# Two feed-forward layers as seven block products per step, their split weights kept in HBM

## The chip, the cores and the metric

The kernel runs on one core of one Trainium2 chip. The metric is the device time of one execution in microseconds (us); a smaller number is better. Engines are named as in the profile: PE (TensorE matmul), PEld (TensorE weight load), DVE (VectorE), ACT (ScalarE), POOL (GpSimd), SP (SyncE, which here issues nearly all DMAs).

## What is computed

Attention with exponential features, then two feed-forward layers on its output. All inputs and the output are fp32.

```python
# attention: q, k, v of (4, 8, 576, 64), w_phi (64, 128)
proj = x @ w_phi; proj -= max(abs(proj), axis=-1)
phi  = concat([exp(proj), exp(-proj)])
kv   = phi(k).T @ v;  z = phi(k).sum(seq)
x    = (phi(q) @ kv) / (phi(q) @ z + 1e-6)          # -> 2304 tokens x 512
# layer 1: w_in 512 x 2048, w_out 2048 x 512
h = x @ w_in;  x = where(h > 0, h, exp(min(h, 0)) - 1) @ w_out
# layer 2: the same sizes
h = x @ w_in;  out = (h * clip(h + 3, 0, 6) / 6) @ w_out
```

## The kernel before

**Split products.** A product of two fp32 matrices is made of three matmuls on the type fp32r: each operand is split in a high half (a copy rounded to fp32r) and a low half (the operand less its high half), and low x high, high x low and high x high are added up in PSUM.

**Attention.** It goes over 16 pairs of heads, in a loop written for all engines; PE runs projections, key-value products, transposes and numerators. Beside it, in pairs 1 to 12, SP loads one 512 KB slot of weights per pair into `w_stage` (`load_slot`, L207), ACT writes its high half (`split_slot_hi`, L333) and POOL its low half (`split_slot_lo`, L263). A slot holds 128 of the 2048 columns of `w_in` and the same 128 rows of `w_out`.

**Feed-forward.** The tokens are cut in 6 chunks of 384 (`n_chunks`), the 2048 hidden columns in 16 tiles of 128 (`ff_tiles`). For each layer, chunk and tile, `up` (L668) issues 12 matmuls of 384 columns into one of four PSUM banks `h_ps`: 4 blocks of the 512 inputs, 3 matmuls each. DVE and ACT make the activation of it (`chunk_steps`, L366 and L516), ACT the high half `g_hi` (L385), POOL the low half `g_lo` (`lo_tile`, L286). `down` (L695) then issues 12 matmuls of 384 columns that add the tile to the four output banks `out_ps`. `feed_forward` (L714) sets the order on PE: up runs `H_LAG` = 2 tiles ahead of down. So both layers are 2 x 6 x 16 = 192 tiles of 24 matmuls.

**Weights.** All 16 slots of a layer stay in SBUF in both halves (`w_hi_a`, `w_lo_a`, `w_hi_b`, `w_lo_b`); the last 4 of the first layer are split during chunk 0, the slots of the second layer in chunks 5 and 6 (`late_slot_of`, L179), on ACT (L392) and DVE (`split_late_slot`, L507). In these stages nothing but the slots' loads and the stores of finished chunks (`sp`, L225 to L244) is on SP's queue.

**Inputs of a chunk.** ACT and DVE split the chunk of activations `xT` into `x_hi`, `x_lo` (`chunk_hi`, `chunk_lo`); ACT and DVE move two finished output banks each back to `xT` (`keep_out`).

Of the kernel before, what the change touches and what calls it, by code (L numbers as in the profile page):

```python
# [7 lines left out]
F32 = mybir.dt.float32  # L8


F32R = mybir.dt.float32r
# [4 lines left out]
P = 128  # L16
# [4 lines left out]
H_LAG = 2  # L21
H_BANKS = 4
G_BUFS = 4
ATTN_SLOTS = 12
# [7 lines left out]
def build(nc, qk, v, w_phi, w_slots, out):  # L32
# [5 lines left out]
    n_slots = w_slots.shape[0]  # L38
    d_model, n_tok = out.shape
    k_tiles = d_model // P  # L40
    ff_tiles = n_slots // 2
    chunk = 384
    n_chunks = n_tok // chunk
    kv_cols = head_dim + ONES_COLS
    slot_cols = 2 * d_model
    late_slots = ff_tiles - ATTN_SLOTS
    assert n_pairs * seq == n_tok * k_tiles and n_chunks * chunk == n_tok
    last_pair = n_pairs - 1

    with ExitStack() as ctx:  # L50
# [10 lines left out]

        w_hi_a = sb("w_hi_a", [P, ATTN_SLOTS, slot_cols], F32R)
        w_lo_a = sb("w_lo_a", [P, ATTN_SLOTS, slot_cols], F32R)
        xT = sb("xT", [P, k_tiles * n_tok])
        x_hi = sb("x_hi", [P, k_tiles, chunk], F32R)
        x_lo = sb("x_lo", [P, k_tiles, chunk], F32R)
        w_stage = sb("w_stage", [P, 2, slot_cols])
# [3 lines left out]
        with ExitStack() as phase:  # L71
# [8 lines left out]
            ident = sb("ident", [P, P])  # L80
            w_twice = sb("w_twice", [P, feat])
            w_bd_hi = sb("w_bd_hi", [P, 2 * feat], F32R)
            w_bd_lo = sb("w_bd_lo", [P, 2 * feat], F32R)
            u = sb("u", [S_TILE, s_tiles * 2, feat])
            row_max = sb("row_max", [S_TILE, 2, s_tiles * 2])
            qT_phi = sb("qT_phi", [P, 2, 2, seq_pad])
            kv = sb("kv", [P, 2, 2, kv_cols])
# [22 lines left out]
        w_in0 = sem("w_in0")  # L110
        w_in1 = sem("w_in1")
# [42 lines left out]

        out_ok = sem("out_ok")
# [13 lines left out]
        def x_cols(k, c):  # L169

            return xT[:, bass.ds(c * chunk + k * n_tok, chunk)]

        def loaded(s):

            if s % 2:
                return w_in1, 16 * ((s - ATTN_SLOTS + 1) // 2)
            return w_in0, 16 * (ATTN_SLOTS + (s - ATTN_SLOTS) // 2 + 1)

        def late_slot_of(g, j):  # L179

# [10 lines left out]
        def _(sp):  # L191
# [23 lines left out]
            load_slot(0)  # L215
            with sp.Fori(2, ATTN_SLOTS + 1) as p:
                load_qk(p)
                load_v(p)
                sp.wait_ge(w_lo_attn, p - 1)
                load_slot(p - 1)  # L220
            with sp.Fori(ATTN_SLOTS + 1, n_pairs) as p:
                load_qk(p)
                load_v(p)
            sp.wait_ge(w_lo_attn, ATTN_SLOTS)
            for s in range(ATTN_SLOTS, n_slots):  # L225
                if used(s - ATTN_SLOTS - 1):
# [12 lines left out]
            for i in range(2):
                sp.wait_ge(out_act, 2 * (2 * n_chunks - 1) + i + 1)  # L240
                sp.dma_start(out_v[:, i, last], xT_v[:, i, last]).then_inc(stored, 16)
                sp.wait_ge(out_dve, 2 * (2 * n_chunks - 1) + i + 1)
                sp.dma_start(out_v[:, 2 + i, last], xT_v[:, 2 + i, last]).then_inc(stored, 16)
            sp.wait_ge(stored, 16 * (n_chunks - 1 + 4))  # L244
# [3 lines left out]
        def _(pool):  # L248
# [14 lines left out]
            def split_slot_lo(s):  # L263
                pool.wait_ge(w_hi_attn, s + 1)
                nc.gpsimd.tensor_tensor(w_lo_a[:, bass.ds(s, 1), :], w_stage[:, 0:1, :],
                                        w_hi_a[:, bass.ds(s, 1), :].bitcast(F32), ALU.subtract
                                        ).then_inc(w_lo_attn, 1)
# [3 lines left out]
            with pool.Fori(1, ATTN_SLOTS + 1) as p:  # L271
                split_lo(p + 1, 0)
                split_slot_lo(p - 1)
                split_lo(p + 1, 1)
            with pool.Fori(ATTN_SLOTS + 1, last_pair) as p:
                split_lo(p + 1, 0)
                split_lo(p + 1, 1)


            for k in range(k_tiles):  # L280
                pool.wait_ge(x_hi_ok, k + 1)
                nc.gpsimd.tensor_tensor(x_lo[:, k, :], x_cols(k, 0), x_hi[:, k, :].bitcast(F32),
                                        ALU.subtract).then_inc(x_lo_ok, 1)


            def lo_tile(t, j):  # L286
                pool.wait_ge(g_hi_ok, t + 1)
                nc.gpsimd.tensor_tensor(g_lo[:, j % G_BUFS, :], g_buf[:, j % 2, :],  # L288
                                        g_hi[:, j % G_BUFS, :].bitcast(F32), ALU.subtract
                                        ).then_inc(g_lo_ok, 1)  # L290
            with pool.Fori(0, 2 * n_chunks) as g:
                for j in range(ff_tiles):
                    lo_tile(g * ff_tiles + j, j)
# [3 lines left out]
        def _(act):  # L297
# [35 lines left out]
            def split_slot_hi(s):  # L333
                act.wait_ge(w_in0, (s + 1) * 16)
                nc.scalar.activation(w_hi_a[:, bass.ds(s, 1), :], w_stage[:, 0:1, :], ACT.Copy
                                     ).then_inc(w_hi_attn, 1)
# [3 lines left out]
            with act.Fori(1, ATTN_SLOTS + 1) as p:  # L340
                q_features(p - 1, 1)
                k_features(p)
                keep_xT(p - 1)
                split_slot_hi(p - 1)
                q_features(p, 0)
            with act.Fori(ATTN_SLOTS + 1, n_pairs) as p:
# [6 lines left out]
            def chunk_hi(layer, g):  # L353

                c = g - layer * n_chunks
                act.wait_ge(h_ok, g * ff_tiles)
                if layer == 1:
                    act.wait_ge(out_act, 2 * (c + 1))
                    act.wait_ge(out_dve, 2 * (c + 1))
                for k in range(k_tiles):  # L360
                    nc.scalar.activation(x_hi[:, k, :], x_cols(k, c), ACT.Copy).then_inc(x_hi_ok, 1)

            def keep_out(g, c):

                for k in range(2):
                    act.wait_ge(out_ok, g * (k_tiles - 1) + k + 1)  # L366
                    nc.scalar.activation(x_cols(k, c), out_ps[:, k, 0:chunk], ACT.Copy).then_inc(out_act, 1)

# [411 lines left out]
```

## Time and profile before

| | |
|---|---|
| runs, median of 3 (lowest to highest) | 1034.82 us (1034.69 to 1036.31) |
| profiled execution: span from its first to its last instruction | 1032.9 us |
| what the median has beyond that span | 1.9 us |
| PE busy | 1026.4 us, 99% |
| DVE, ACT, POOL busy | 379.9, 360.4, 270.6 us |
| HBM read, written | 31.03, 4.72 MB |

The profile page gives busy shares and the chain of work that ended last; matmuls are pipelined, so PE's pace is read from the distance of starts and not from the duration of one. The table's span is the profiled execution's own time; the runs are timed from outside and come out 1.9 us longer.

### The profile page before, as it was taken

The numbers are of one execution on the slowest core, as the hardware profiler recorded it, in microseconds if no ns is written. First come the engines' busy times: TensorE is split into PE (matmuls) and PEld (weight loads), VectorE is DVE, ScalarE is ACT, GpSimd is POOL, SyncE is SP. The second block draws the span as 40 slices with busy tenths as digits, with TensorE's granted clock in tenths as the row PEclk, the third lists the DMA queues.
The fourth block names the chain that finished last, engine by engine and source line by source line (L and its number), as shares of the span: only waits on it lengthen the run. The fifth ranks groups of instructions, "written<-read, shape, count | busy, mean of one in ns | idle before, by whom it ended". The sixth has DMA issues, their size and how long they took to land.

```text
span 1032.9 us, 17295 instructions
## 1 busy us (share of the span) xinstructions
PE 1026.4 (99%) x6642; PEld 1025.5 (99%) x6642; DVE 379.9 (37%) x599; ACT 360.4 (35%) x645; POOL 270.6 (26%) x247
## 2 busy tenths in 40 slices
PE   8999999999999999999999999999999999999998
PEld 8999999999999999999999999999999999999998
DVE  5777777754232332322423455121121121211211
ACT  2454445434232322322323445233232332322322
POOL 1444333222222222222222222212222222222221
PEclk9999999999999999999999999999999999999999
DMA  3333333212000000000000232000000000000000
GB/s 89 93 104 106 106 109 109 69 53 82 1 1 1 1 0 0 0 0 0 0 0 0 81 122 82 1 1 32 1 30 0 0 30 0 30 0 0 30 0 30
DMA packets 31303, 36.05 MB, mean 35 GB/s; under 512 B 19889, under 2 KB 23089, under 8 KB 31281
## 3 DMA queue, kind: packets, MB, share of 16 engines
q1 hardware_dynamic: 31120, 35.69, 10.9%
q8 instruction: 14, 0.23, 0.1%
q10 hardware_dynamic: 160, 0.07, 0.0%
q14 instruction: 9, 0.07, 0.0%
HBM read 31.03 MB, written 4.72 MB: 35 GB/s over the span
## 4 chain that ended last, share of the span: by engine, by line
PE 99%; DVE 0%; DMA 0%; ACTq 0%; issue 0%
PE h_ps L690 39%; PE out_ps L708 39%; PE kv_ps L614 7%; PE num_ps L639 6%; PE proj_ps L589 6%; PE qT_ps L626 2%; PE qT_ps L649 1%; DMA w_twice<-w_phi 0%; DVE u L454 0%; DVE row_max L446 0%; DVE xT L505 0%; DVE w_bd_lo L549 0%; ACTq L299 0%; DVE w_bd_hi L545 0%
## 5 line engine op out<-in xcount | busy, mean ns | idle before, releaser
L288 POOL TENSOR_TENSOR g_lo<-g_buf,g_hi 128x384 fp32r<-128x384 f32 x192 | 194.4, 1013 | 617.3 <-ACT g_hi L385 617.3
L708 PE MATMUL out_ps<-g_lo,w_hi_a 128*128 128x384 f32 x576 | 193.6, 336 | 0.0
L708 PE MATMUL out_ps<-g_hi,w_hi_a 128*128 128x384 f32 x576 | 193.5, 336 | 0.0
L708 PE MATMUL out_ps<-g_hi,w_lo_a 128*128 128x384 f32 x576 | 193.4, 336 | 0.0
L690 PE MATMUL h_ps<-x_lo,w_hi_a 128*128 128x384 f32 x576 | 193.3, 336 | 0.0
L690 PE MATMUL h_ps<-x_hi,w_lo_a 128*128 128x384 f32 x576 | 193.2, 335 | 0.0
L690 PE MATMUL h_ps<-x_hi,w_hi_a 128*128 128x384 f32 x576 | 192.6, 334 | 0.0
L537 DVE SCALAR_TENSOR_TENSOR g_buf<-t_buf,h_ps 128x384 f32<-128x384 f32 x96 | 53.2, 554 | 302.1 <-ACT t_buf L380 302.1
L385 ACT ACTIVATE g_hi<-g_buf 128x384 fp32r<-128x384 f32 x192 | 101.0, 526 | 131.7 <-DVE g_buf L530 68.4
L524 DVE TENSOR_SCALAR t_buf<-h_ps 128x384 f32<-128x384 f32 x96 | 53.5, 558 | 199.2 <-PE h_ps L690 199.2
L380 ACT ACTIVATE t_buf<-h_ps,half_col 128x384 f32<-128x384 f32 x96 | 55.8, 582 | 203.0 <-PE h_ps L690 202.4
L375 ACT ACTIVATE t_buf<-t_buf 128x384 f32<-128x384 f32 x96 | 50.4, 525 | 191.8 <-DVE t_buf L524 191.8
L708 PEld LDWEIGHTS out_ps<-g_hi,w_hi_a 128*128 128x128 f32 x576 | 108.2, 188 | 0.0
L708 PEld LDWEIGHTS out_ps<-g_hi,w_lo_a 128*128 128x128 f32 x576 | 108.2, 188 | 0.0
L690 PEld LDWEIGHTS h_ps<-x_lo,w_hi_a 128*128 128x128 f32 x576 | 108.2, 188 | 0.0
L690 PEld LDWEIGHTS h_ps<-x_hi,w_lo_a 128*128 128x128 f32 x576 | 108.2, 188 | 0.0
L690 PEld LDWEIGHTS h_ps<-x_hi,w_hi_a 128*128 128x128 f32 x576 | 108.1, 188 | 0.0
L708 PEld LDWEIGHTS out_ps<-g_lo,w_hi_a 128*128 128x128 f32 x576 | 108.0, 188 | 0.0
L260 POOL TENSOR_TENSOR qk_lo<-qk_raw,qk_hi 128x576 fp32r<-128x576 f32 x30 | 42.5, 1418 | 131.9 <-DVE qk_hi L431 131.9
L614 PE MATMUL kv_ps<-v_ones,k_phi 116*128 116x96 f32 x640 | 73.8, 275 | 0.0
L614 PEld LDWEIGHTS kv_ps<-v_ones,k_phi 116*128 116x128 f32 x640 | 72.7, 192 | 0.0
L530 DVE SCALAR_TENSOR_TENSOR g_buf<-t_buf,h_ps 128x384 f32<-128x384 f32 x96 | 53.2, 554 | 49.2 <-ACT t_buf L375 49.2
(68 smaller groups left out, 1457.1 us busy)
## 6 DMA issues: line engine op xcount, KB each, us to landing
w_stage<-w_slots SPq DMA_DIRECT2D x32, 512.0 KB, 3.3
qk_raw<-qk SPq DMA_DIRECT2D x32, 288.0 KB, 4.2
v_ones<-v SPq DMA_DIRECT2D x32, 145.0 KB
out<-xT SPq DMA_DIRECT2D x5, 768.0 KB, 3.5
out<-xT SPq DMA_DIRECT2D x4, 192.0 KB, 2.0
w_twice<-w_phi ACTq DMA_DIRECT2D x2, 32.0 KB, 3.4
```

The costliest lines, as they stand in the source:

```text
L288: nc.gpsimd.tensor_tensor(g_lo[:, j % G_BUFS, :], g_buf[:, j % 2, :], g_hi[:, j % G_BUFS, :].bitcast(F32), ALU.subtract).then_inc(g_lo_ok, 1)
L375: nc.scalar.activation(tile, tile, ACT.Exp).then_inc(t_ok, 1)
L380: nc.scalar.activation(tile, h_ps[:, j % H_BANKS, 0:chunk], ACT.Relu, bias=half_col[:, 0:1], scale=1.0 / 6.0).then_inc(t_ok, 1)
L385: nc.scalar.activation(g_hi[:, j % G_BUFS, :], g_buf[:, j % 2, :], ACT.Copy).then_inc(g_hi_ok, 1)
L524: nc.vector.tensor_scalar(tile, h, 0.0, None, ALU.min).then_inc(clip_ok, 1)
L530: nc.vector.scalar_tensor_tensor(out=g_buf[:, j % 2, :], in0=tile, scalar=-1.0, in1=h, op0=ALU.add, op1=ALU.max).then_inc(g_ok, 1)
L537: nc.vector.scalar_tensor_tensor(out=g_buf[:, j % 2, :], in0=tile, scalar=1.0, in1=h, op0=ALU.min, op1=ALU.mult).then_inc(g_ok, 1)
L589: last = nc.tensor.matmul(out_tile, a, b, start=(i == 0), stop=(i == n - 1))
L614: last = nc.tensor.matmul(kv_ps[:, at:at + kv_cols], k_phi[:, h, t, sign, :], v_ones[:, h, t, :], start=(t == 0), stop=(t == s_tiles - 1))
L639: last = nc.tensor.matmul(num_ps[0:S_TILE, h, t * kv_cols:(t + 1) * kv_cols], qT_phi[:, h, sign, t * S_TILE:(t + 1) * S_TILE], kv[:, h, si ...
L690: last = nc.tensor.matmul(h_ps[:, j % H_BANKS, 0:chunk], a[:, cols], b[:, k, :], start=(i == 0), stop=(i == 3 * k_tiles - 1))
L708: last = nc.tensor.matmul(out_ps[:, k, 0:chunk], a[:, cols], b[:, j % G_BUFS, :], start=(j == 0 and i == 0), stop=(j == ff_tiles - 1 and i ...
```

## The change

**Seven products.** The feed-forward goes over 3 blocks of 768 tokens, and within each over 8 pairs of hidden tiles: 2 x 3 x 8 = 48 steps `q`. The up product of a step, a 2 x 2 by 2 x 2 block product (two halves of 256 inputs, two hidden tiles, two halves of 384 tokens), is computed from 7 block products instead of 8, each with 2 x 3 = 6 matmuls of 384 columns (`multiply`). It needs sums and differences of blocks of weights (`w_sums`) and of activations (`x_sums`), and both halves of 7 operands on either side. The products accumulate in two PSUM banks `up_ps`; on the way ACT copies bank 0 out three times (`tap`) and a fourth time at its end (`keep_c21`), and DVE adds taps to bank 1 (`keep_c11`, `keep_c22`, `keep_c12`).

**Down.** `down(q, k)` issues 2 x 3 matmul pairs of 512 and 256 columns (or 256 and 512), since 768 fp32 columns straddle PSUM banks; down runs `LAG` = 2 steps behind up, one of its four parts between products.

**Weights.** A two-slot ring `w_ring` holds the split operands of two steps, `d_ring` those of `w_out`. The first 8 steps of a layer are "fresh" (steps 0 to 7 and 24 to 31): SP loads the raw weights (512 KB of `w_up`, 512 KB of `w_down` into a single buffer `d_raw`), ACT and DVE split them (POOL for steps 0 and 1, in attention), and SP writes the split operands to HBM: 1792 KB `up_split` (`spill_up`) and 1024 KB `down_split` (`spill_down`). The other 32 steps load those back (`load_up`, `load_down`).

**Activations.** Low halves of the operands T3, T4, B22 are made on POOL, the others on DVE; those of block 0 all on POOL, in attention pairs 8 to 13. `g_lo` stays on POOL, now 1536 columns per step.

The diff, cut to what the steps of the prediction use:

```diff
+        @block.sync
...
+            def load_raw_down(q):
+                if q == 0:
+                    sp.wait_ge(qk_lo_ok, 2 * n_pairs)
+                else:
+                    sp.wait_ge(d_lo_ok, st.tile(q))
+                sp.dma_start(d_raw[:, :, :].rearrange("p a b -> p (a b)"), w_down[st.tile(q), :, :]
+                             ).then_inc(d_in, 16)
+            def spill_up(q):
+                sp.wait_ge(*w_low_ok(q, 1))
+                sp.dma_start(up_split[st.tile(q), :, :], w_ring[:, q % 2, :, :].rearrange("p a b -> p (a b)").bitcast(F32)
+                             ).then_inc(w_spilled[q % 2], 16)
...
+            for q in range(st.total + LAG):
+                if st.fresh(q + 2):
+                    load_raw_up(q + 2)
+                if st.fresh(q):
+                    load_raw_down(q)
...
+                if st.fresh(q):
+                    spill_up(q)
+                if st.fresh(q - 1):
+                    spill_down(q - 1)
+                if q + 2 < st.total and not st.fresh(q + 2):
+                    load_up(q + 2)
+                if q < st.total and not st.fresh(q):
+                    load_down(q)
...
+        @block.scalar
...
+            def w_split(q, n):
+                if n == 0:
+                    act.wait_ge(w_in[q % 2], 16 * (st.tile(q) // 2 + 1))
+                    if q >= 2:
+                        act.wait_ge(prod_ok, PRODS * (q - 2) + 2)
+                    if st.fresh(q - 2):
+                        act.wait_ge(w_spilled[q % 2], 16 * st.spills(q - 2))
...
+            for q in range(1, st.total + 1):
...
+                gate(q - 1)
+                if real:
+                    tap(q, 0)
+                if st.fresh(q + 1):
+                    w_split(q + 1, 1)
...
+                g_split(q - 1)
...
+                if st.fresh(q - 1):
+                    d_split(q - 1)
...
+                    tap(q, 1)
+                if st.fresh(q + 2):
+                    w_split(q + 2, 0)
...
+                    tap(q, 2)
...
+                    keep_c21(q)
...
+        @block.vector
...
+                activate(q - 1)
+                if real:
+                    keep_c11(q)
...
+                if st.fresh(q + 1):
+                    w_low(q + 1, 1)
+                if st.fresh(q - 1):
+                    d_low(q - 1)
...
+                if st.fresh(q + 2):
+                    w_sums(q + 2)
+                if i == ff_pairs - 2 and x + 1 < LAYERS * n_blocks:
+                    x_sums(x + 1)
+                if real:
+                    keep_c22(q)
+                if st.fresh(q + 2):
+                    w_low(q + 2, 0)
...
+                    keep_c12(q)
+                if q < st.per_layer:
+                    clip(q)
...
+        @block.tensor
...
+                    up_first(q)
+                    up_second(q)
+                    if late:
+                        down(q - LAG, 0)
+                    up_sixth(q)
+                    up_fifth(q)
+                    if late:
+                        down(q - LAG, 1)
+                    up_seventh(q)
+                    if late:
+                        down(q - LAG, 2)
+                    up_fourth(q)
+                    up_third(q)
+                    if late:
+                        down(q - LAG, 3)
```

On PE `up_sixth`, `up_seventh` and `up_fourth` wait for taps 0, 1 and 2 of their step, `up_fifth` and `up_third` for `keep_c11` and `keep_c22`, `up_first` for `keep_c21` and `up_second` for `keep_c12` of the step before. `w_split(q, 0)` writes the operands A11, A12 (512 columns), `w_split(q, 1)` the other five (1280).

Two places in the order of instructions. SP, around the first two fresh steps. Before, it has the late slots alone here (`w_stage` is their buffer):

```order
L228 DMA w_stage<-w_slots 128x1024 [waits w_lo_attn]
L228 DMA w_stage<-w_slots 128x1024
L228 DMA w_stage<-w_slots 128x1024 [waits w_lo_late] x18
L235 ISA [waits out_dve,out_act]
L235 DMA out<-xT 128x4x384
```

After, from step 1 on (`w_raw`, `d_raw` raw weights; `up_split`, `down_split` the copies in HBM):

```order
L298 DMA w_raw<-w_up 128x1024 [waits w_lo_pool]
L306 DMA d_raw<-w_down 128x1024 [waits d_lo_ok]
L311 DMA up_split<-w_ring 128x3584 [waits w_lo_pool]
L316 DMA down_split<-d_ring 128x2048 [waits d_lo_ok]
L298 DMA w_raw<-w_up 128x1024 [waits w_lo_dve]
L306 DMA d_raw<-w_down 128x1024 [waits d_lo_ok]
L311 DMA up_split<-w_ring 128x3584 [waits w_lo_dve]
```

Each spill of `up_split` now stands behind a load of `d_raw`, which waits for the subtraction that frees that buffer.

ACT, in a tile of chunk 0 before (`t_buf` the activation, `w_hi_b` a late slot's high half):

```order
L375 ACTIVATE t_buf<-t_buf 128x384 [waits clip_ok]
L385 ACTIVATE g_hi<-g_buf 128x384 [waits g_ok]
L392 ACTIVATE w_hi_b<-w_stage 128x1024 [waits w_in0]
L375 ACTIVATE t_buf<-t_buf 128x384 [waits clip_ok]
L385 ACTIVATE g_hi<-g_buf 128x384 [waits g_ok]
L392 ACTIVATE w_hi_b<-w_stage 128x1024 [waits w_in1]
```

ACT, in step 1 after (`t_up` activation, `taps` copies of bank 0, `w_ring` and `d_ring` high halves of weights):

```order
L552 ACTIVATE t_up<-t_up 128x1536 [waits clip_ok,pads_ok]
L571 ACTIVATE taps<-up_ps 128x384 [waits sum_ok,prod_ok]
L537 ACTIVATE w_ring<-w_raw 128x1280 [waits prod_ok,w_sum_dve]
L564 ACTIVATE g_hi<-t_up 128x1536 [waits g_ok]
L546 ACTIVATE d_ring<-d_raw 128x1024 [waits d_in]
L571 ACTIVATE taps<-up_ps 128x384 [waits sum_ok,prod_ok]
L537 ACTIVATE w_ring<-w_raw 128x512 [waits w_spilled1,prod_ok,w_in1]
L571 ACTIVATE taps<-up_ps 128x384 [waits sum_ok,prod_ok]
L577 ACTIVATE h_up<-up_ps 128x384 [waits g_ok,prod_ok]
```

The split of the 512 columns, which waits for a spill to have landed (`w_spilled1`), stands between the second and the third tap.

## Rows read from the trace of the kernel before

**Rows 1.** Page, parts 1 and 2: busy times, granted clock, DMA by fortieths of the span.
```profile
PE 1026.4 (99%) x6642; PEld 1025.5 (99%) x6642; DVE 379.9 (37%) x599; ACT 360.4 (35%) x645; POOL 270.6 (26%) x247
PEclk9999999999999999999999999999999999999999
DMA  3333333212000000000000232000000000000000
```
**Rows 2.** Windows: us, busy us (x instructions) by engine, granted clock, DMA share, GB/s.
```profile
40.00:260.00 220.00, 220.00 (x1921) 219.93 (x1921) 148.48 (x205) 101.57 (x171) 75.00 (x49) 1.00 0.30 91
400.00:600.00 200.00, 200.00 (x1152) 200.00 (x1151) 70.07 (x120) 63.75 (x120) 48.33 (x48) 1.00 0.04 13
```
**Rows 3.** Timeline, one tile's hand-over: start us, duration us, engine, line, operation.
```profile
271.82 0.33 PE L690 MATMUL h_ps<-x_hi,w_hi_a 128*128 128x384 f32 x1
271.99 0.34 PE L708 MATMUL out_ps<-g_hi,w_lo_a 128*128 128x384 f32 x1
272.19 0.56 DVE L524 TENSOR_SCALAR t_buf<-h_ps 128x384 f32<-128x384 f32 x1 [2.46 <-PE h_ps L690]
272.78 0.53 ACT L375 ACTIVATE t_buf<-t_buf 128x384 f32<-128x384 f32 x1 [2.49 <-DVE t_buf L524]
```
**Rows 4.** Timeline, matmuls of 256 columns, first at the start, then 6 us later.
```profile
6.51 0.41 PE L589 MATMUL proj_ps<-w_bd_lo,qk_hi 128*116 128x256 f32 x1
6.72 0.41 PE L589 MATMUL proj_ps<-w_bd_hi,qk_hi 128*116 128x256 f32 x1
...
13.20 0.28 PE L589 MATMUL proj_ps<-w_bd_hi,qk_hi 128*116 128x256 f32 x1
13.32 0.28 PE L589 MATMUL proj_ps<-w_bd_hi,qk_lo 128*116 128x256 f32 x1
```
**Rows 5.** Groups by line and shape: busy us, mean ns of one, idle us before.
```profile
L589 PEld LDWEIGHTS proj_ps<-w_bd_hi,qk_hi 128*116 128x116 f32 x160 | 29.3, 183 | 0.0
L385 ACT ACTIVATE g_hi<-g_buf 128x384 fp32r<-128x384 f32 x192 | 101.0, 526 | 131.7 <-DVE g_buf L530 68.4 <-DVE g_buf L537 63.3
L392 ACT ACTIVATE w_hi_a<-w_stage 128x1024 fp32r<-128x1024 f32 x12 | 12.5, 1044 | 0.0
L367 ACT ACTIVATE xT<-out_ps 128x384 f32 x18 | 8.9, 492 | 10.3 <-PE out_ps L708 10.1
L512 DVE TENSOR_TENSOR w_lo_a<-w_stage,w_hi_a 128x1024 fp32r<-128x1024 f32 x12 | 14.6, 1216 | 0.0
L436 DVE CAST qk_hi<-qk_raw 128x576 fp32r<-128x576 f32 x2 | 0.9, 460 | 1.3 <-DMA qk_raw<-qk 1.3
L288 POOL TENSOR_TENSOR g_lo<-g_buf,g_hi 128x384 fp32r<-128x384 f32 x192 | 194.4, 1013 | 617.3 <-ACT g_hi L385 617.3
L265 POOL TENSOR_TENSOR w_lo_a<-w_stage,w_hi_a 128x1024 f32 x12 | 28.2, 2351 | 4.6 <-ACT w_hi_a L335 4.5
```
**Rows 6.** One line, L495 on DVE (ns min/median/max), and the timeline around its first start.
```profile
L495 DVE TENSOR_TENSOR x_lo<-xT,x_hi x44: 543/547/1070, 291.7 to 960.5; 128x384 fp32r<-128x384 f32 x44
...
291.25 1.01 POOL L288 TENSOR_TENSOR g_lo<-g_buf,g_hi 128x384 fp32r<-128x384 f32 x1 [3.19 <-ACT g_hi L385]
291.74 1.41 DVE L495 TENSOR_TENSOR x_lo<-xT,x_hi 128x384 fp32r<-128x384 f32 x2 [1.12 <-ACT x_hi L361]
```
**Rows 7.** Page, part 6, DMA issues: count, KB each, median us from issue to landing.
```profile
w_stage<-w_slots SPq DMA_DIRECT2D x32, 512.0 KB, 3.3
out<-xT SPq DMA_DIRECT2D x5, 768.0 KB, 3.5
out<-xT SPq DMA_DIRECT2D x4, 192.0 KB, 2.0
```
**Rows 8.** The end: PE's last matmul (timeline), and two windows after it, columns as in rows 2.
```profile
1029.10 0.34 PE L708 MATMUL out_ps<-g_hi,w_hi_b 128*128 128x384 f32 x1
...
1030.50:1031.50 1.00, 0.00 (x0) 0.00 (x0) 0.00 (x0) 0.00 (x0) 0.00 (x0) 1.00 1.02 366
1031.50:1032.90 1.40, 0.00 (x0) 0.00 (x0) 0.00 (x0) 0.00 (x0) 0.00 (x0) 0.58 0.39 138
```

More of the change, by code:

```diff
@@ L20, with __init__, fresh, tile @@
 WARM_UP = 10
[L21 to L24, printed above, removed]
+A_COLS = 2 * P
+HALF = 384
+BANK = 512
+N_OPS = 7
+N_RAW = 4
+A11, A12, A22, S1, S2, S3, S4 = range(N_OPS)
+B11, B21, T2, T1, T3, T4, B22 = range(N_OPS)
+PRODS, TAPS, SUMS = 7, 4, 3
+LAYERS = 2
+LAG = 2
+X_PREP = 8
 def used(count):
     return not isinstance(count, int) or count > 0
-def build(nc, qk, v, w_phi, w_slots, out):
+class Steps:
+    def __init__(self, n_blocks, pairs):
+        self.n_blocks, self.pairs = n_blocks, pairs
+        self.per_layer = n_blocks * pairs
+        self.total = LAYERS * self.per_layer
+    def fresh(self, q):
+        return 0 <= q < self.total and q % self.per_layer < self.pairs
+    def tile(self, q):
+        return q // self.per_layer * self.pairs + q % self.pairs
+    def fresh_step(self, q):
+        return q // self.per_layer * self.per_layer + q % self.pairs
+    def spills(self, q):
+        return sum(self.fresh(n) for n in range(q % 2, q + 1, 2))
+    def loads(self, q):
+        return sum(not self.fresh(n) for n in range(q % 2, q + 1, 2))
+    def block(self, q):
+        return q // self.pairs
+    def operands(self, x):
+        if x == 0:
+            return (B11, B21, B22, T2, T1, T3, T4)
+        return (B11, B21, T2, T1, T3, T4, B22)
+    def on_pool(self, x, k):
+        return x == 0 or k in (T3, T4, B22)
+    def split(self, x, k):
+        return x * N_OPS + self.operands(x).index(k) + 1
+    def low(self, x, k):
+        mine = self.on_pool(x, k)
+        n = sum(self.on_pool(y, j) == mine for y in range(x) for j in self.operands(y))
+        upto = self.operands(x)[:self.operands(x).index(k) + 1]
+        return n + sum(self.on_pool(x, j) == mine for j in upto)
+def build(nc, qk, v, w_phi, w_up, w_down, up_split, down_split, out):
     n_pairs, _, _, seq = qk.shape
@@ new lines, in g_split, with tap @@
+            def g_split(q):
+                act.wait_ge(g_ok, q + 1)
+                if q >= 2:
+                    act.wait_ge(down_ok, k_tiles * (q - 1))
+                nc.scalar.activation(g_hi[:, q % 2, :, :], t_up[:, :, :], ACT.Copy).then_inc(g_hi_ok, 1)
+            def tap(q, n):
+                act.wait_ge(prod_ok, PRODS * q + (1, 3, 5)[n])
+                if q > 0:
+                    act.wait_ge(sum_ok, SUMS * (q - 1) + (1, 3, 2)[n])
+                nc.scalar.activation(taps[:, n, :], up_ps[:, 0, 0:HALF], ACT.Copy).then_inc(tap_ok, 1)
@@ L714, in feed_forward, with wait_low, multiply @@
-            def feed_forward(g, ahead=0):
-                for j in range(ahead, H_LAG):
-                    up(g, j)
-                for j in range(ff_tiles):
-                    if j + H_LAG < ff_tiles:
-                        up(g, j + H_LAG)
-                    down(g, j)
+            def wait_low(x, k):
+                pe.wait_ge(xo_lo_pool if st.on_pool(x, k) else xo_lo_dve, st.low(x, k))
+            def multiply(q, bank, a, b, first=True):
+                m = 0
+                for k in range(2):
+                    cols = slice(a * A_COLS + k * P, a * A_COLS + (k + 1) * P)
+                    for s, o in ((1, xo_hi), (0, xo_lo), (0, xo_hi)):
+                        last = nc.tensor.matmul(up_ps[:, bank, 0:HALF], w_ring[:, q % 2, s, cols], o[:, b, k, :],
+                                                start=(first and m == 0), stop=(m == 5), skip_group_check=True)
+                        m += 1
+                last.then_inc(prod_ok, 1)
@@ new lines, in up_first, with up_second @@
+            def up_first(q):
+                if st.fresh(q):
+                    pe.wait_ge(*w_low_ok(q, 0))
+                else:
+                    pe.wait_ge(w_loaded[q % 2], 16 * st.loads(q))
+                wait_low(st.block(q), B11)
+                if q > 0:
+                    pe.wait_ge(tap_ok, TAPS * q)
+                multiply(q, 0, A11, B11)
+            def up_second(q):
+                wait_low(st.block(q), B21)
+                if q > 0:
+                    pe.wait_ge(sum_ok, SUMS * q)
+                multiply(q, 1, A12, B21)
```

723 lines of the change are left out of this document (444 added, 279 removed).

## The prediction

> **What bounds the kernel now.** Read the page's busy shares first: PE 99%, no other engine above 37%, and the granted clock in its top digit throughout [rows 1]. Then the windows: in the feed-forward PE issues 1152 matmuls of 384 columns in 200 us, 0.1736 us each [rows 2], and never waits. So every matmul taken away is worth 0.1736 us, as long as nothing else makes PE wait. Third, the hand-over between engines: the last matmul of a product issues from 271.82 to 271.99, DVE starts on its bank at 272.19, ACT 0.03 us after DVE has ended [rows 3]. I count 0.2 us from PE's issue to the reader and 0.05 us for the other hand-overs.
>
> **Matmuls.** Up goes from 192 x 12 = 2304 matmuls of 384 columns to 48 x 7 x 6 = 2016. The 288 that go are worth 288 x 0.1736 = **-50.0 us**. Down keeps its columns, as 1152 pairs of 512 and 256. Matmuls of 256 columns start 0.12 us apart at full clock [rows 4]; on the line through 256 and 384 columns one of 512 takes 0.23, the pair 0.35, as two of 384 do now: 0. Should a weight load not hide behind 256 columns, a pair would cost up to 0.07 us more, 79 us in all; but loads of 183 ns do hide behind matmuls 0.12 us apart [rows 4, 5], so that end is excluded. A step is then 42 + 48 matmuls, 90 x 0.1736 = 15.6 us of PE.
>
> **Attention.** Twelve slot splits (2.35 us on POOL, 1.04 on ACT [rows 5]) leave the pairs; block 0's operands and the weights of two steps come, in pairs 8 to 13. At some 2.1 ns per column on POOL this puts up to 8 us more into one pair's 13.6 us, on an engine that was busy for 75 of 220 us [rows 2]: 0, at most +5 if a split of a head pair comes late.
>
> **One fresh step, followed on all engines.** Durations come from [rows 5, 6]: ACT 526 ns at 384 columns and 1044 at 1024, so 0.63 at 512, 1.25 at 1280, 1.46 at 1536; DVE with two operands from SBUF 547 ns and 1216, so 1.48 at 1280 and 1.75 at 1536; POOL 1013 and 2351, so 3.42 at 1536. A bank's tap is 0.49, DVE's reading of a bank 0.56. `clip` is DVE's half-rate form if it goes like the cast (460 ns for 576 columns), 0.96, else 1.75; I take 0.96, since both read one operand from SBUF. Let 0 be the issue of the last up matmul of step q-1. PE's own places are then: down 3 until 2.1, first 3.1, second 4.2, down 0 6.25, sixth 7.3, fifth 8.3, down 1 10.4, seventh 11.5, down 2 13.5, fourth 14.6, third 15.6.
>
> DVE `keep_c12` ends at 0.76, `clip` at 1.75; ACT `gate` at 3.25, tap 0 at 3.8 (needed at 6.25: hidden), `w_split(q+1, 1)` at 5.1; DVE `activate` at 5.05, `keep_c11` at 5.6 (needed at 7.3: hidden), `w_low(q+1, 1)` at 7.1; ACT `g_split` at 6.6, `d_split` at 7.7, tap 1 at 8.2 (needed at 10.4: hidden). POOL could start `g_low` at 6.7 and DVE `d_low(q-1)` at 7.75.
>
> Here the two meet. DVE's 384-column subtraction takes 547 ns in the middle and 1070 at most; the one that started at 291.74, while POOL ran until 292.26, was such a long one: 292.26 + 0.55 is 291.74 + 1.07 [rows 6]. So it waited for POOL's whole instruction. By the Trainium skill (SBUF — State Buffer, "Who interferes with whom") a DVE instruction with two SBUF inputs and a GpSimd instruction that reads SBUF exclude each other, and the one that starts second waits to the end; these rows agree. I take the wait: `g_low` runs from 7.2 to 10.6, `d_low` from 10.6 to 11.85. (Without it `d_low` would end at 8.95, 2.9 us earlier.)
>
> Only now can SP go on. It stands at `load_raw_down(q)`, which needs `d_raw` free, and `spill_up(q)` is behind it on SP's queue. At 11.9 the 512 KB load is issued; such a one lands after 3.3 us [rows 7], at 15.2. The 1.835 MB of the spill follow in the DMA queue. Its rate is in no row: two stores of 192 and 768 KB differ by 1.5 us, 393 GB/s [rows 7], full DMA engines moved 366 GB/s [rows 8], and in attention 91 GB/s at a share of 0.30, 303 GB/s [rows 2]. I take 366, since those were stores on busy engines: 5.0 us (4.7 to 6.1), landed at **20.2**. The Trainium skill (DMA: Bandwidth & Descriptors, "Anatomy of one DMA") gives 2.0 us plus bytes over 436 GB/s, 5.4 us for both together in place of the 5.0 and 1.4 us of data here plus the fixed part, so 7.4 in place of 8.3 us; the sum would be 9 us lower by it.
>
> ACT has been waiting since 8.2 in `w_split(q+2, 0)`, because the ring's slot may not be overwritten before its spill has landed, and tap 2 is queued behind it. The split ends at 20.85, the tap at 21.4. PE has been ready for the fourth product since 13.5: 7.9 us idle. DVE's `keep_c22` fits beside the fourth product. At full clock fourth and third would end at 23.5.
>
> **The clock.** After PE's last matmul (issued until 1029.27) the granted clock fell: a mean of 0.58 over 1031.5 to 1032.9 means half clock from 1031.72 on, 2.45 us after it [rows 8]. And PE's first projections ran 0.21 us apart, at 6.5 us, where 6 us later it is 0.12 [rows 4]: after a pause it starts at 1.2 GHz and keeps it for several us. So an idle time of 7.9 us should end at 1.2 GHz, and the two products that end the step take 4.2 us in place of 2.1. I take the whole 2.1 (bounds 0 and 2.1); what runs slowly after it is covered by the next wait. The step is **25.6 us** long. In the second layer `clip` is gone and everything comes 0.5 us earlier: 25.1.
>
> **How many steps.** The wait for a spill of the step itself hits steps 1 to 5 and 25 to 29 (steps 0 and 24 issue theirs early, steps 6, 7, 30, 31 split no weights two steps ahead). Steps 1 to 5 have 7.3, 13.5 and 3 x 15.6 us of PE work, 67.7 together; they take 5 x 25.6 = 128.0: **+60.3**. Steps 25 to 29: 5 x (25.1 - 15.6) = **+47.4**.
>
> **The hand-overs between layers.** In step 22 the raw load of step 24 queues behind reloads of 1792 and 1024 KB (7.9 us at 366 GB/s) and lands some 11 us into the step; DVE then has 4 weight sums (1.7) and 4 activation sums (3.8) ahead of `keep_c22`, which ends near 17 where 14.6 is needed: 2.5 late. Steps 23 and 24 wait in the same way by 2 to 4 us (24 for its own late spill), and in steps 6 and 7 sums and low halves of the next block stand ahead of `keep_c22`, 2 us each. I put **+13** for all five (0 to 25). In the other steps the reload of 2.88 MB takes 7.9 us of 15.6: hidden; if it is not, the third rival. The end gets +0.7: the last stores hold 384 KB in place of 192.
>
> **Sum**, against the profiled execution: 1032.9 - 50.0 + 60.3 + 47.4 + 13 + 0.7 = 1104.3; with the 1.9 us that the median of the runs has beyond that span, **1106 us**, 7% slower.
>
> **Rivals.**
> - *No wait* (faster). If the spill lands by 12.4, split and tap end by 13.5 and PE never waits: 1034.8 - 50.0 + 0.7 + some 5 = **990 us**. For it: no engine is near its limit, DVE has 9.5 us of work in a fresh step of 15.6, ACT 7.8 (the durations above, with 1.7 for the weight sums). Against it: with no blocking at all the landing comes at 17.3, and even twice the DMA rate would not bring that to 12.4. It needs an order of events that I have misread. 0.06.
> - *The wait, but milder.* Without POOL's blocking (on rows of one kind of subtraction) 10 x 2.9 = 29 us go: **1077**. Without the slow clock 10 x 2.1 go: **1085**. Without both, 1056. The spacing after a pause and the long subtraction speak against it, the small number of rows for it. 0.22.
> - *DMA becomes the bound.* A reload step needs 2.88 MB in 15.6 us, 185 GB/s. At 150 GB/s it would take 19.2 us: 32 steps by 3.6, and the spills another 7 us in ten steps: about **1290 us**. The 366 GB/s of [rows 8] are against it; somewhat slower rows of 14 KB would give 1135 to 1160. 0.08.
> - *As forecast*, 1090 to 1135: 0.64.
>
> **Range.** 1070 to 1135 holds the forecast with the bounds of spill rate (-3 to +12), hand-overs (-13 to +12) and clock, and most of the milder case; it leaves out some 0.19. A measurement of this kernel tells 0.2% (2 us) from no change. Slower is all but the first rival: 0.93; faster 0.06; the same 0.01.
>
> **What would show it.** In the waits of the changed kernel: ACT at the 512-column write of `w_ring` waiting for DMA about 12 us, ten times; PE waiting for tap 2 some 8 us, ten times; a granted clock below 1 in just these steps, around 230 to 350 and in the first third of layer 2, and 1.00 in the reload steps, which take 15.6 us each. Weights' subtraction of 1024 columns on DVE above 1.22 us shows the blocking. I am wrong if step 2 to 5 take 16 us, if spills are issued before the raw loads' wait, or if reload steps wait for DMA.

## The result, and the profile after

The changed kernel takes **1112.41 us** (median of 4 runs, 1110.93 to 1113.43), the kernel before 1035.13 beside it (4 runs): a ratio of 1.075, interval 1.0734 to 1.0766. Forecast: 1106, range 1070 to 1135. The profiled execution spans 1109.9 us at a mean granted clock of 0.955.

The page, parts 1 and 2, the rows that answer to [rows 1]:
```profile
PE 1012.0 (91%) x6354; PEld 951.5 (86%) x6354; DVE 511.9 (46%) x588; ACT 410.9 (37%) x554; POOL 279.0 (25%) x125
...
PE   8999999985666999999999896677799999999998
...
PEclk9999999997888999999999999888899999999999
DMA  3222222404444474554455344343367644545432
```
PE has 288 matmuls less, and two dips where it was flat before, each of about five slices of 28 us, with the clock down in four of each. They are the fresh steps of the two layers. The waits (engine, line, waited for: us in total, times, longest) name the chain:
```profile
DVE h_up L824 <- ACT taps L571: 248.9, 40, 9.5
...
ACT w_ring L537 <- DMA up_split<-w_ring: 125.8, 11, 13.0
...
PE up_ps L1004 <- ACT taps L571: 84.2, 13, 11.4
```
ACT stands 11 times at the 512-column write of `w_ring` until the store has landed: 11.5 to 13.0 us in each of steps 1 to 5 and 25 to 29, and 6.5 us in step 24. PE stands behind ACT's tap for 84 us. Read in step 2, from the timelines of the five engines put in order of time (start us, duration us):
```profile
269.15 3.77 POOL L458 TENSOR_TENSOR g_lo<-t_up,g_hi 128x1536 fp32r<-128x1536 f32 x1 [21.67 <-ACT g_hi L564]
270.05 3.94 DVE L792 TENSOR_TENSOR d_ring<-d_raw,d_ring 128x1024 fp32r<-128x1024 f32 x1 [0.51 <-ACT d_ring L546]
274.02 0.33 SPq L306 DMA_DIRECT2D d_raw<-w_down  x1
274.40 0.43 SPq L311 DMA_DIRECT2D up_split<-w_ring  x1
...
282.50 0.63 ACT L537 ACTIVATE w_ring<-w_raw 128x512 fp32r<-128x512 f32 x1 [12.11 <-DMA up_split<-w_ring]
283.03 0.47 ACT L571 ACTIVATE taps<-up_ps 128x384 f32<-128x384 f32 x1
283.65 0.66 PE L1004 MATMUL up_ps<-xo_hi,w_ring 128*128 128x384 f32 x1 [8.81 <-ACT taps L571]
284.11 0.52 PE L1004 MATMUL up_ps<-xo_lo,w_ring 128*128 128x384 f32 x1
284.43 0.84 PE L1004 MATMUL up_ps<-xo_hi,w_ring 128*128 128x384 f32 x2
```
DVE's `d_low` starts while POOL runs and ends 1.07 us after it; only then SP issues the raw load and the store behind it; 8.0 us after its issue the store has landed, ACT splits and taps, and PE goes on after a pause of 8.8 us, at 0.32 us per matmul instead of 0.174. The windows of the same step and of a step with reloads (columns as in [rows 2]):
```profile
268.00:274.50 6.50, 6.50 (x37) 5.75 (x37) 5.99 (x5) 2.39 (x3) 3.77 (x1) 1.00 0.00 0
...
276.00:283.00 7.00, 0.00 (x0) 0.00 (x0) 0.00 (x0) 0.50 (x1) 0.00 (x0) 0.58 0.99 399
283.00:287.50 4.50, 3.85 (x12) 3.88 (x13) 1.16 (x2) 1.00 (x3) 0.00 (x0) 0.51 0.49 191
287.50:290.00 2.50, 2.50 (x17) 2.25 (x16) 1.51 (x2) 0.64 (x1) 0.00 (x0) 1.00 0.02 7
440.00:456.00 16.00, 16.00 (x94) 14.85 (x93) 4.57 (x6) 4.95 (x6) 3.50 (x1) 1.00 0.48 181
```
While the DMA engines move 399 GB/s, the store for the most part, no engine computes until ACT's split; while PE computed (268 to 274.5) they did nothing. The two follow each other where they could lie side by side. In the reload step PE never stops.

The account by steps, from one start of `keep_c12` (DVE, line 829) to the next (the forecast of the last but one row is what its other terms leave of the 1104.3):

| steps | measured, us | forecast, us |
|---|---|---|
| 1 to 5 | 126.1 | 128.0 |
| 25 to 29 | 127.4 | 125.5 |
| 6, 7, 22, 23, 24 | 89.7 | 91.1 |
| the 32 others | 506.4 | 500.0 (32 x 15.62) |
| all ahead of step 1 and behind step 47 | 260.2 | 259.7 |
| span | 1109.9 | 1104.3 |

### The profile page after: what moved, and what is told of

It reads as the page before. It is cut to its first block, busy times and chain, and to the rows that moved or that the text cites. A ratio compares the mean times of both kernels' runs of the same rounds, so it can differ in the third digit from the quotient of the medians.

```text
span 1109.9 us, 15813 instructions
## 1 busy us (share of the span) xinstructions
PE 1012.0 (91%) x6354; PEld 951.5 (86%) x6354; DVE 511.9 (46%) x588; ACT 410.9 (37%) x554; POOL 279.0 (25%) x125
## 4 chain that ended last, share of the span: by engine, by line
PE 76%; DMA 10%; DVE 7%; ACT 4%; issue 3%; SPq 0%; ACTq 0%; DVEq 0%
PE out_ps L1030 29%; PE up_ps L1004 28%; DMA up_split<-w_ring 8%; PE kv_ps L940 6%; PE num_ps L965 6%; PE proj_ps L915 5%; DVE d_ring L792 3%; PE qT_ps L952 1%; ACT d_ring L546 1%; ACT g_hi L564 1%; DMA w_raw<-w_up 1%; PE qT_ps L975 1%; ACT taps L571 1%; DVE t_up L799 0%; ACT w_ring L537 0%
## 5 line engine op out<-in xcount | busy, mean ns | idle before, releaser
L1004 PE MATMUL up_ps<-xo_hi,w_ring 128*128 128x384 f32 x1344 | 392.1, 350 | 90.2 <-ACT taps L571 84.2
L1004 PEld LDWEIGHTS up_ps<-xo_hi,w_ring 128*128 128x128 f32 x1344 | 258.2, 197 | 100.6 <-issue 94.9
L1030 PE MATMUL out_ps<-g_hi,d_ring 128*128 128x512 f32 (+1 forms) x1536 | 336.6, 342 | 0.0
L458 POOL TENSOR_TENSOR g_lo<-t_up,g_hi 128x1536 fp32r<-128x1536 f32 x48 | 172.2, 3587 | 635.1 <-ACT g_hi L564 635.1
L1030 PEld LDWEIGHTS out_ps<-g_hi,d_ring 128*128 128x128 f32 x1536 | 255.7, 191 | 27.0
L1004 PE MATMUL up_ps<-xo_lo,w_ring 128*128 128x384 f32 x672 | 233.8, 348 | 0.0
L1030 PE MATMUL out_ps<-g_lo,d_ring 128*128 128x512 f32 (+1 forms) x768 | 198.7, 340 | 0.0
L1030 PEld LDWEIGHTS out_ps<-g_lo,d_ring 128*128 128x128 f32 x768 | 132.8, 190 | 18.2
L824 DVE TENSOR_TENSOR h_up<-taps,up_ps 128x384 f32<-128x384 f32 x48 | 26.5, 553 | 248.9 <-ACT taps L571 248.9
L1004 PEld LDWEIGHTS up_ps<-xo_lo,w_ring 128*128 128x128 f32 x672 | 132.5, 197 | 3.8
L564 ACT ACTIVATE g_hi<-t_up 128x1536 fp32r<-128x1536 f32 x48 | 71.4, 1488 | 28.5 <-DVE t_up L799 20.6
L577 ACT ACTIVATE h_up<-up_ps 128x384 f32<-128x384 f32 x48 | 23.6, 491 | 118.2 <-PE up_ps L1004 118.2
```

Source lines behind the costliest of these rows:

```text
L458: nc.gpsimd.tensor_tensor(g_lo[:, q % 2, :, :], t_up[:, :, :], g_hi[:, q % 2, :, :].bitcast(F32), ALU.subtract).then_inc(g_lo_ok, 1)
L564: nc.scalar.activation(g_hi[:, q % 2, :, :], t_up[:, :, :], ACT.Copy).then_inc(g_hi_ok, 1)
L1004: last = nc.tensor.matmul(up_ps[:, bank, 0:HALF], w_ring[:, q % 2, s, cols], o[:, b, k, :], start=(first and m == 0), stop=(m == 5), skip_ ...
L1030: last = nc.tensor.matmul(out_ps[:, at:at + piece.stop - piece.start], d_ring[:, q % 2, s, r, cols], g[:, q % 2, r, piece], start=(i == 0 ...
```

## Experiments

All stand beside the kernel before, measured on the same chip: 1034.7 to 1034.8 us. Edits are shown against the changed kernel.

**The store first on SP's queue.**
```diff
             for q in range(st.total + LAG):
+                if st.fresh(q):
+                    spill_up(q)
                 if st.fresh(q + 2):
                     load_raw_up(q + 2)
...
-                if st.fresh(q):
-                    spill_up(q)
```


> Only the order on SP's queue changes: the store of step q's split up weights is issued ahead of the raw load of step q+2 and ahead of the raw down load that waits for DVE's subtraction of the down weights. Theory (the store is late because it stands behind that wait; the engines and the DMA have room): ACT no longer waits 12 us at the 512-column write of w_ring, PE no longer waits 8 us for tap 2, steps 1 to 5 and 25 to 29 fall from 25 us to 16 or 17, so 1112 - 10 x 9 or 10 = 1010 to 1022 us, below the kernel before by 1 to 2%. Rival (the transfers of a fresh step, some 4.3 MB, are the limit themselves, wherever the store stands): the ten steps stay above 23 us, 1095 us or more. Between them (the raw loads are now late in turn and w_sums or d_split wait for them): 1030 to 1080 us, with DVE waiting at w_raw or ACT at d_raw.

1012.59 us, 0.9791 of the kernel before (0.9769 to 0.9813): 100 us came back. Of its page, part 1 and two DMA issues of part 6:
```profile
PE 989.4 (98%) x6354; PEld 931.4 (92%) x6354; DVE 506.4 (50%) x588; ACT 412.0 (41%) x554; POOL 279.7 (28%) x125
...
up_split<-w_ring SPq DMA_DIRECT2D x16, 1792.0 KB, 10.8
...
w_raw<-w_up SPq DMA_DIRECT2D x16, 512.0 KB, 10.9
```
The ten steps take 14.8 to 15.8 us. The store itself lands later after its issue than before (10.8 us, median, for 8.1), and nobody waits for it: it is issued in the step before. The same bytes move, so the transfers were not the limit. DVE's `d_low` is blocked as long as before (3404 ns on average there):
```profile
L792 DVE TENSOR_TENSOR d_ring<-d_raw,d_ring 128x1024 fp32r<-128x1024 f32 x16 | 54.7, 3417 | 16.1 <-ACT d_ring L546 16.1
```
So in the eight of the ten steps that now run at PE's pace (15.79 us) the blocking costs nothing by itself; before, it cost what stood behind it.

**Ending the blocking of `d_low`.**
```diff
 def g_low(q):
     pool.wait_ge(g_hi_ok, q + 1)
+    if st.fresh(q): pool.wait_ge(d_lo_ok, st.tile(q) + 1)
```


> In the ten fresh steps GpSimd's subtraction of the activations starts only when DVE's subtraction of the down weights has ended; nothing else moves. Theory (the two block each other, and the DVE one stands in the chain to the store): DVE's d_low takes 1.2 us instead of 3.7 to 3.9, the store is issued and lands 2.5 to 2.7 us sooner, the ten steps fall by as much: 1112 - 27 = about 1085 us. Rival 1 (d_low takes 3.7 us by itself): 1112 us, d_low unchanged. Rival 2 (the landing is set by the DMA queues, not by the issue): d_low falls to 1.2 us, but the landing stays where it is and the time at 1108 to 1112 us.

1092.14 us (1.0561, 1.0544 to 1.0579), 20 less, 27 expected. The group of `d_low` (busy us, mean ns | idle before):
```profile
L794 DVE TENSOR_TENSOR d_ring<-d_raw,d_ring 128x1024 fp32r<-128x1024 f32 x16 | 21.2, 1326 | 16.3 <-ACT d_ring L548 16.3
```
and the timelines of POOL and DVE in step 2:
```profile
270.16 3.55 POOL L460 TENSOR_TENSOR g_lo<-t_up,g_hi 128x1536 fp32r<-128x1536 f32 x1 [19.12 <-DVE d_ring L794]
270.27 3.73 DVE L775 TENSOR_TENSOR w_raw<-w_raw 128x256 f32<-128x256 f32 x1
```
Its mean falls from 3404 ns to 1326, and in step 2 the store is issued 9.1 us after `keep_c12` instead of 11.8. The blocking is not gone: it now hits a weight sum that takes 0.41 us alone and 3.73 here, which the wait for the store hides. Steps 1 to 4 fall to 22.5 to 22.9 us, by 2.4 to 2.8 each, and steps 25 to 29 by 1.4 to 3.1. Step 5 does not fall (25.3 us): there the store landed 10.1 us after its issue. In this profiled execution, at 1100.83 the slowest of five, steps 6, 7, 8 and 31 are longer by 0.6, 2.7, 1.2 and 1.7 us, so a part of the gain is given back there; how much in the others no profile shows. Both rivals fall.

Step 26 of the changed kernel shows such a shift without any edit. DVE's copies of the last block's output put its subtractions off, and POOL meets `w_low` (1.49 us in step 27) instead of `d_low`:
```profile
706.44 3.51 POOL L458 TENSOR_TENSOR g_lo<-t_up,g_hi 128x1536 fp32r<-128x1536 f32 x1 [22.94 <-ACT g_hi L564]
706.68 4.63 DVE L782 TENSOR_TENSOR w_ring<-w_raw,w_ring 128x1280 fp32r<-128x1280 f32 x1
711.23 1.21 DVE L792 TENSOR_TENSOR d_ring<-d_raw,d_ring 128x1024 fp32r<-128x1024 f32 x1
```

**The split behind the tap.**
```diff
-                if st.fresh(q + 2): w_split(q + 2, 0)
                 tap(q, 2)
                 keep_c21(q)
+                if st.fresh(q + 2): w_split(q + 2, 0)
```


> On ACT the 512-column split of step q+2's weights, the instruction that waits for the store, moves from ahead of tap 2 to behind the last copy of step q's products. Theory (the loss is that tap 2 stands behind this wait on ACT's queue): PE no longer waits for tap 2; the wait then stands ahead of the next step's gate and g_split, which have some slack, so that a part of each step's 9.5 us comes back: about 1062 us, between 1040 and 1085. Rival (the wait costs the same wherever it stands, since everything on ACT behind it is late by as much): 1105 us or more, with PE waiting by 8 us at another place.

1066.89 us (1.031, 1.0293 to 1.0327): as expected. The fresh steps take 20.3 to 22.3 us. Its waits show where the rest went:
```profile
DVE w_ring L782 <- ACT w_ring L537: 75.2, 11, 8.5
...
PE up_ps L1004 <- DVE h_up L829: 35.4, 10, 5.2
```
The store still lands late, and what stands behind the split is now DVE's `w_low` and `keep_c12`, and with it PE's next step. Moving the waiter gives back less than half of what moving the store does.

**The store before the load, behind the same wait.**
```diff
 def load_raw_down(q):
     ... sp.wait_ge(d_lo_ok, st.tile(q))
+    spill_up(q)
     sp.dma_start(d_raw ...)
...
-                if st.fresh(q):
-                    spill_up(q)
```


> The store of step q's up weights still stands behind SP's wait for DVE's subtraction of the down weights, but ahead of the 512 KB raw down load that is issued after the same wait. Theory (the store shares the DMA queues with the load ahead of it: 512 KB at 366 GB/s are 1.4 us, and 0.4 us of issue): the store lands 1.4 to 1.8 us sooner, 10 times: 1112 - 14 to 18, about 1096 us. Rival (the store's 8.1 us are its own, and the load ahead of it costs no time): it is issued 0.4 us sooner and lands 8.1 us later, 1108 us. What the whole position behind the wait costs is then the rest of the 100 us that came back when the store was issued ahead of it.

1093.81 us (1.058, 1.0562 to 1.0597), 18.6 less. The store lands 6.6 us after its issue (median) instead of 8.1, the load behind it 7.8 instead of 4.2. So the load ahead of the store did cost time: of the 100 us it is a fifth. The other 81 came back only when the store also left its place behind the wait.

**PE kept busy while it waits.** 120, 62 and 70 matmuls of 128 columns into unused columns of the up bank, in the ten steps:
```diff
                     if late:
                         down(q - LAG, 2)
+                    if q in FILLED:
+                        keep_warm(120)     # 62, 70
                     up_fourth(q)
...
```


> In the ten fresh steps PE runs 120 extra matmuls of 128 columns into columns of the up bank that nobody reads, while it would wait for tap 2; the copy of the 22 product on DVE waits for their end. Worked out from 256 columns in 0.12 us, they take some 7.7 us of the 8.8 us wait. Theory (the clock falls because PE stands still, and 12 matmuls after the wait run 0.32 instead of 0.174 us apart): the granted clock stays at 1.00 in these steps, the 12 matmuls take 2.1 us instead of 3.9, 10 x 1.8 = 18 us less: about 1094 us. Rival (the slow matmuls have another cause, the full DMA for one): spacing and time as they are, 1112 us. If the clock falls all the same, the extra matmuls take longer than the wait and the time is 1130 us or more.

> The same as the run with 120 extra matmuls, with 62 of them: the 120 took 13.5 us at a granted clock of 1.00, 0.111 us each and not 0.064, so 62 take 6.9 us of the 8.8 us wait. Theory (the clock falls because PE stands still): the granted clock stays near 1.00, the matmuls after the wait run 0.174 us apart, and 10 x 1.8 = 18 us go: about 1094 us, 1088 to 1100. Rival (the slow matmuls have another cause, the busy DMA for one): the spacing of 0.32 us stays, and so does 1112 us.

> As the runs with 120 and 62 extra matmuls, with 70: 7.9 us at 0.1135 us each (62 took 7.04). With 62, the waits that were left were between 0.2 and 4 us, and the two-product stretch behind them ran at full clock in the steps where under 2 us were left, at half clock where 2.1 and 2.2 were left. Theory (the clock falls because PE stands still, and costs 1.8 us in each of ten steps): with 0 to 1.3 us left nearly all steps keep a clock of 1.00, the ten steps take 23.3 to 23.8 us instead of 25.3, and the time is 1092 to 1098 us. Rival (the clock costs the step little, because the copy chain behind it waits for the next transfer anyway): clock near 1.00, but steps of 24.5 us or more and 1104 us or more.

With 120: 1146.08 us (1.1078, 1.1059 to 1.1096), since they took 13.5 us and not 7.7. But the mean clock was 0.998. PE's timeline in step 2 with 120, and then with 62:
```profile
275.50 13.51 PE L1087 MATMUL up_ps<-xo_hi 128*128 128x128 f32 x120
288.85 0.40 PE L1008 MATMUL up_ps<-xo_hi,w_ring 128*128 128x384 f32 x1
289.08 0.34 PE L1008 MATMUL up_ps<-xo_lo,w_ring 128*128 128x384 f32 x1
289.26 0.51 PE L1008 MATMUL up_ps<-xo_hi,w_ring 128*128 128x384 f32 x2
289.61 0.35 PE L1008 MATMUL up_ps<-xo_lo,w_ring 128*128 128x384 f32 x1
```
```profile
274.02 7.04 PE L1087 MATMUL up_ps<-xo_hi 128*128 128x128 f32 x62
283.14 0.66 PE L1008 MATMUL up_ps<-xo_hi,w_ring 128*128 128x384 f32 x1 [2.08 <-ACT taps L573]
283.60 0.52 PE L1008 MATMUL up_ps<-xo_lo,w_ring 128*128 128x384 f32 x1
283.92 0.84 PE L1008 MATMUL up_ps<-xo_hi,w_ring 128*128 128x384 f32 x2
284.56 0.52 PE L1008 MATMUL up_ps<-xo_lo,w_ring 128*128 128x384 f32 x1
```
Without a pause the same matmuls run some 0.18 us apart, and 0.32 with 2.08 us of pause left. The DMA traffic differs between these two, so it needs its own test: with 62, the twelve matmuls behind the wait in step 3 (0.23 us of pause left) and in step 4 (2.17 us left), columns as in [rows 2]:
```profile
309.06:311.06 2.00, 2.00 (x12) 2.00 (x13) 1.05 (x2) 0.49 (x1) 0.00 (x0) 1.00 0.75 305
334.13:337.62 3.49, 3.49 (x13) 3.49 (x13) 1.04 (x2) 0.49 (x1) 0.00 (x0) 0.58 0.06 26
```
The clock is full beside 305 GB/s and low beside 26, so the traffic is not the cause, and PE's own standing still is the one that is left. The length of the pause alone does not tell what follows: with 62, full clock came behind 1.57 us in step 25, but 0.55 behind 1.11 us in step 28, which goes against the reading that the run with 70 was built on. And in step 1 with 70 the clock was 0.50 through the whole set, 14.8 us without a pause, and rose only behind it; why is open.

In time it shows only in part: 1106.14 us with 62 (1.0694, 1.0673 to 1.0714) and 1101.42 with 70 (1.0639, 1.0621 to 1.0657), both above what was expected (1088 to 1100, and 1092 to 1098). With 62, the five steps whose twelve matmuls ran at a clock of 1.00 (3, 5, 25, 27 and 29) take 24.0 us on average and the five others 25.6: the slow clock costs a step about 1.6 us. With 70 (profiled at 1109.89, the slowest of five) seven of the ten steps keep it there and take 23.5 to 25.7 us, four of them 23.5 to 23.6; in the others pauses of 1.6 and 2.3 us are left, or the set itself ran at 1.2 GHz (15.03 us in step 1). For all ten together no version kept the clock without new delays, so that sum stays open, with 11 us returned in the median.

**Towards a faster kernel.** With the store first, DVE's copy of the 22 product moved ahead of the sums:
```diff
+                if real: keep_c22(q)
                 if st.fresh(q + 2): w_sums(q + 2)
                 if i == ff_pairs - 2 ...: x_sums(x + 1)
-                if real: keep_c22(q)
```


> The store first in SP's order, as in the run at 1012.6 us, and on DVE the copy of the 22 product ahead of the sums of weights and activations for later steps. Theory (PE's last waits of that run, 7.8 us in five for this copy, come from its place behind these sums): they go, nothing takes their place, 1003 to 1008 us. Rival (the sums that now follow are late in turn for the splits two steps on): 1010 to 1014 us.

1010.07 us (0.9767, 0.9753 to 0.978; 5 runs). PE's waits for that copy fell from 7.8 us to 3.5, but the intervals of the two runs overlap: a gain of 2.5 us is not settled, and 1003 to 1008 was missed. The time is the rival's; whether its cause holds was not tried. This is the fastest median of the study, 2.3% below the kernel before.

Then the `g_low` wait of the second experiment on top:

> As the run before (store first, copy of the 22 product ahead of the sums), and GpSimd's subtraction of the activations waits for DVE's of the down weights. Theory (with the store no longer behind d_low its blocking is hidden, so that ending it brings nothing): within 2 us of the run before. Rival 1 (blocked DVE work still is on the path in the fresh steps and at the hand-over): 5 to 10 us less than the run before. Rival 2 (GpSimd, now later, makes PE wait for the low half of the activations): 3 us more or worse.

1013.85 us (0.9798, 0.9785 to 0.9811), 3.8 more than without: the second rival's size, but not its wait, for PE waits nowhere for POOL's low half. `d_low` takes 1.3 us here too, in vain; PE's waits for DVE's `keep_c22` rise from 3.5 us to 5.9 and for `keep_c11` from 1.6 to 2.1. That the blocking now meets other DVE work, as in the second experiment, is an argument and was not tried by itself.

## Why the prediction was right

**The chain.** Every link stood as forecast: `d_low` blocked, the store behind SP's wait, ACT at the split, tap 2 behind it, PE idle, half clock. The forecast's terms put 60.3 + 47.4 = 107.7 us on steps 1 to 5 and 25 to 29, and they take just that beyond PE's work in it (253.5 less 145.8 us). That it fits so well is in part luck: layer 1 is 1.9 us below its forecast and layer 2 1.9 above.

Undoing the one link that holds the others, SP's order, brings the ten steps to 156.5 us: 97 of the 107.7 come back. Most of the rest was never the store's. Steps 1 and 2, which have 7.3 and 13.5 us of PE's work, take 15.3 and 14.8 even then, with waits of PE for the taps and for DVE's copy of the 22 product; the forecast put these 9 us down to the wait for the spill.

**Its sizes.** From the raw load's issue to ACT's split the forecast has 8.3 us, step 2 shows 8.5. By the Trainium skill (DMA: Bandwidth & Descriptors, "Anatomy of one DMA") the estimate was 7.4; that fit of the Trainium skill is for transfers issued through GpSimd, and these are issued from SP. The measurement decides for the larger one. PE's pauses were 11.4, 8.8, 7.5, 6.8 and 7.2 us in steps 1 to 5, forecast 7.9 for the steps from 3 on. A fresh step of 25.6 us took 25.2 on average in layer 1. In layer 2 it was forecast 0.5 shorter and came out 0.3 longer (25.5). The missing `clip` does show: in steps 25 and 28 SP issues the raw load 10.9 us after `keep_c12`, in step 2 after 11.4. But steps 25 and 26, at 26.2 and 26.5, carry the last block's `keep_out`, which the forecast left out: two copies of 0.8 us on ACT between split and tap 2 in step 25, and in step 26 two on DVE, ahead of the blocked `w_low` that is shown above. Steps 27 to 29 take 24.9 on average.

**The blocking.** The wait of 2.9 us that was taken from one long instruction in [rows 6] is 2.5 to 2.7 here in nine of the ten steps: 3.7 to 3.9 us for 1.2. The rule of the Trainium skill (SBUF — State Buffer, "Who interferes with whom") agrees with the second experiment and with step 26: whichever DVE instruction with two inputs from SBUF starts while POOL's subtraction runs waits for its end.

**What was off.** The term "a step is then 42 + 48 matmuls, 90 x 0.1736 = 15.6 us of PE", with "the pair 0.35, as two of 384 do now: 0": reload steps take 15.79. In 32 steps that, with 1.4 us in step 30, is 6.5 us, more than the forecast's whole miss in the span (5.6). PE's timelines: in the kernel before, the first row of a stretch of 12 `down` matmuls, of one of 12 up matmuls, and of the next; then one of the reload steps, the first row of a stretch of 12 up matmuls, of one of `down` (6 pairs), and so on:
```profile
401.33 0.34 PE L708 MATMUL out_ps<-g_hi,w_lo_a 128*128 128x384 f32 x1
...
403.41 0.34 PE L690 MATMUL h_ps<-x_hi,w_lo_a 128*128 128x384 f32 x1
...
405.50 0.34 PE L708 MATMUL out_ps<-g_hi,w_lo_a 128*128 128x384 f32 x1
```
```profile
441.03 0.34 PE L1004 MATMUL up_ps<-xo_hi,w_ring 128*128 128x384 f32 x1
...
443.13 0.86 PE L1030 MATMUL out_ps<-g_hi,d_ring 128*128 128x256 f32 x4
...
445.24 0.34 PE L1004 MATMUL up_ps<-xo_hi,w_ring 128*128 128x384 f32 x1
...
447.34 0.85 PE L1030 MATMUL out_ps<-g_hi,d_ring 128*128 128x512 f32 x4
```
Over 25 such steps two products take 2.09 us on average, as 12 up matmuls did before (2.09). Six pairs take 2.11, where 12 `down` matmuls took 2.08: a pair costs 0.352 us and not the 0.347 of two matmuls of 384 columns. So 0.12 of the 0.17 us that a step is longer lies in the pairs, whose price the forecast put at 0 by a line through 256 and 384 columns; the other 0.05 is in the up matmuls. PE does not wait in either. Why a pair costs more was not tried; in the fastest version these steps take 15.79 as well.

**Rivals.** *No wait* is what the kernel does once SP's order is turned, but not its 990 us: these left some 5 us for all that is not PE's work or the end. In the run at 1012.59 that rest is 28 us of the span: 10.4 in steps 6, 7, 22, 23 and 24, 9.3 in steps 1 and 2, 7.0 in the pace of the 40 others, and the rest at the ends. *Milder* falls by the rows of `d_low` and of the clock. *DMA the bound* falls: reload steps do not wait, and the DMA engines move 399 GB/s in the fresh step.

## What to carry to other kernels

A queue that issues transfers in program order is an engine like the others: ask of every issue what the ones ahead of it wait for. Here a store whose data were ready stood behind a wait for a subtraction that it has nothing to do with, and cost ten per cent; moving it up beat moving its waiter, or shortening what it waited behind. A DVE instruction that POOL blocks can be traded for another, but the blocking moves and does not go away; with the store out from behind it, it cost eight of the ten steps nothing.

## What the runs showed of the hardware beside that

- Matmuls of 128 columns took 0.111 us each at a granted clock of 1.00 (120 in 13.5 us), about as long as the 0.12 of 256 columns [rows 4]; their price cannot be read off a line through wider ones. The Trainium skill (TensorE: Matmul & The Clock Gate, "LDWEIGHTS (loading the stationary operand)") puts a weight load at its columns over 1.2, in ns; worked out for 128 columns that is 107 ns. As an estimate of what paces these matmuls it agrees with the 0.111 us. In step 1 of the run with 70, at a granted clock of 0.50, they ran 0.212 us apart (70 in 15.03 us), so the price goes with the clock.
- The clock may fall late. In the version at 1010 us PE paused for 1.81 us, ran its next six matmuls some 0.18 us apart behind the first, and only within the six pairs behind them did the clock fall to half, until 607.17 (PE's timeline):
```profile
602.39 0.41 PE L1004 MATMUL up_ps<-xo_hi,w_ring 128*128 128x384 f32 x1 [1.81 <-DVE h_up L824]
602.63 0.34 PE L1004 MATMUL up_ps<-xo_lo,w_ring 128*128 128x384 f32 x1
...
604.64 0.84 PE L1030 MATMUL out_ps<-g_lo,d_ring 128*128 128x256 f32 x2
605.28 1.48 PE L1030 MATMUL out_ps<-g_hi,d_ring 128*128 128x256 f32 x4
```
